# Linear attention with experts: the first chunks reordered, one expansion moved from GpSimd to VectorE, query rows requested earlier

## What was changed

The stream of TensorE for the first three chunks is written out by hand: the first scores stand before the second exponents, the third scores and second outputs before the first state product. Throwaway products of the identity are 15 in place of 13 at the start, and two more groups of two follow (each product is `keep_warm`'s, into bank 6, which nothing reads). The third decays are made on ScalarE and masked on GpSimd before the loop. VectorE, not GpSimd, expands the operands of the exponents for the second step in time, and copies the gate columns before it makes the low parts. The reciprocal of chunk 0 follows the weighting of chunk 2. The sync engine asks for query and key rows once the outputs that read the buffer are done, and only then waits for the output gate and the new state, in front of the other rows.

```diff
@@ -372,13 +372,14 @@
             def load(i):
 
                 n = i % 3
+                t = tile_of_step(i)
                 if i >= 3:
                     sp.wait_ge(o_done, i - 2)
+                sp.dma_start(qkT[n][0:QROWS].rearrange("p x n t -> p (x n t)"), qk_rows[t]).then_inc(qk_in[n], 16)
+                if i >= 3:
                     sp.wait_ge(eo_ready, i - 2)
                     if i - 3 < STATES:
                         sp.wait_ge(c_done, i - 2)
-                t = tile_of_step(i)
-                sp.dma_start(qkT[n][0:QROWS].rearrange("p x n t -> p (x n t)"), qk_rows[t]).then_inc(qk_in[n], 16)
                 sp.dma_start(kvo[n], kvo_rows[t]).then_inc(kvo_in[n], 16)
 
             def store(i):
@@ -533,11 +534,8 @@
 
             def expand_gates(c):
 
-                if c >= 2:
-                    pool.wait_ge(e_done, B * (c - 1))
+                pool.wait_ge(e_done, B * (c - 1))
                 pool.wait_ge(w_ready, B * (c - 1) + 1)
-                if c == 1:
-                    pool.wait_ge(exp_first, 2)
                 ch.step(g.tensor_tensor(exp_rows[c % 2][0:HD], split_gates[0:HD, c * P:(c + 1) * P].unsqueeze(1).broadcast_to([HD, H, P]),
                                         head_of[0:HD, :].unsqueeze(2).broadcast_to([HD, H, P]), ALU.mult))
                 g.tensor_tensor(exp_cols[c % 2][HD:P], split_gates[HD:P, c * P:(c + 1) * P].unsqueeze(1).broadcast_to([HD, B, P]),
@@ -571,6 +569,7 @@
             ch.step(g.memset(ph[KD[2][1]:P, 2, :], 0.0))
             ch.step(g.memset(ph[KD[2][1]:KD[2][1] + 1, 2, :], 1.0))
             pool.sem_inc(pads_ready, 1)
+            mask_decays(2)
             pool.wait_ge(g_ready, 1)
             for i in range(NT + 2):
                 c, b = ORDER[min(i, NT - 1)]
@@ -582,11 +581,11 @@
                         decay_state(i)
                 if i >= 2:
                     finish_x(i - 2)
-                if 0 < i and i + 1 < NT:
+                if 1 < i and i + 1 < NT:
                     mask_decays(i + 1)
                 if 1 <= i <= NT:
                     gate_times_den(i - 1)
-                if i < NT and b == 1 and c + 1 < C:
+                if B < i < NT and b == 1 and c + 1 < C:
                     expand_gates(c + 1)
                 if i == 2:
                     ch.step(g.memset(ones_bf[:, :], 1.0))
@@ -742,12 +741,13 @@
             high_parts(FIRST)
             decays(0)
             decays(1)
+            decays(2)
             act.wait_ge(g_rest, 1)
             s.activation(gr, gr, ACT.Exp).then_inc(g_exp, 1)
             s.activation(gf, gG, ACT.Exp).then_inc(g_exp, 1)
             high_parts(REST)
             for i in range(NT + 3):
-                if 0 < i and i + 1 < NT:
+                if 1 < i and i + 1 < NT:
                     decays(i + 1)
                 if i < NT:
                     out_gate(i)
@@ -928,11 +928,17 @@
                 for a in range(2):
                     v_.tensor_tensor(end_decay[:, a, :, :], eG_end.broadcast_to([BH, BH // 2, C]),
                                      pair[:, a, :].unsqueeze(2).broadcast_to([BH, BH // 2, C]), ALU.mult).then_inc(g_parts, 1)
-                low_parts(REST, 1).then_inc(exp_first, 1)
                 dve.wait_ge(g_tr, 1)
                 v_.tensor_copy(tdecay.rearrange("p a c h -> p (a c h)"), bank[6][:, 0:2 * C * BH])
                 v_.tensor_copy(sdecay.rearrange("p n c -> p (n c)"), bank[7][:, 0:BH // 2 * C]).then_inc(g_ready, 1)
-                dve.wait_ge(g_ready, 1)
+                low_parts(REST, 1).then_inc(exp_first, 1)
+                dve.wait_ge(exp_first, 2)
+                dve.wait_ge(g_high, 6)
+                dve.wait_ge(pads_ready, 4)
+                v_.tensor_tensor(exp_rows[1][0:HD], split_gates[0:HD, P:2 * P].unsqueeze(1).broadcast_to([HD, H, P]),
+                                 head_of[0:HD, :].unsqueeze(2).broadcast_to([HD, H, P]), ALU.mult)
+                v_.tensor_tensor(exp_cols[1][HD:P], split_gates[HD:P, P:2 * P].unsqueeze(1).broadcast_to([HD, B, P]),
+                                 batch_of[HD:P, :].unsqueeze(2).broadcast_to([HD, B, P]), ALU.mult).then_inc(exp_next, 1)
 
             def gate_reciprocal(i):
                 dve.wait_ge(w_ready, i + 1)
@@ -985,10 +991,12 @@
                     v_.tensor_copy(state[b], d).then_inc(state_ready, 1)
 
             for i in range(NT + 2):
-                if i >= 2:
+                if i >= 3:
                     gate_reciprocal(i - 2)
                 if i < NT:
                     weigh(i)
+                if i == 2:
+                    gate_reciprocal(0)
                 if i == 0:
                     rest_of_sources()
                 if 1 <= i <= NT:
@@ -1347,17 +1355,28 @@
                 last.then_inc(g_tr, 1)
 
             pe.wait_ge(consts, 1)
-            keep_warm(13, bank[6])
+            keep_warm(15, bank[6])
             exponents(0)
-            for i in range(NT + 3):
-                if i + 1 < NT:
+            scores(0)
+            exponents(1)
+            keep_warm(2, bank[6])
+            exponents(2)
+            keep_warm(2, bank[6])
+            scores(1)
+            outputs(0)
+            exponents(3)
+            gate_columns()
+            scores(2)
+            outputs(1)
+            for i in range(1, NT + 3):
+                if i >= 4 and i + 1 < NT:
                     exponents(i + 1)
-                if i < NT:
+                if i == 2:
+                    exponents(4)
+                if 3 <= i < NT:
                     scores(i)
-                if 1 <= i <= NT:
+                if 3 <= i <= NT:
                     outputs(i - 1)
-                if i == 1:
-                    gate_columns()
                 if 2 <= i <= STATES + 1:
                     pe.wait_ge(state_ready, i - 1)
                 if i >= 7 and (i - 3) % B == 0:
```

## What the kernel has to compute

```python
for t in range(S):
    m_new = np.maximum(f_gate[:, :, t] + m, i_gate[:, :, t])
    f_stab = np.exp(f_gate[:, :, t] + m - m_new)
    i_stab = np.exp(i_gate[:, :, t] - m_new)
    m = m_new
    C = f_stab[..., None, None] * C + i_stab[..., None, None] * np.einsum('bhd,bhe->bhde', vt, kt)
    n = f_stab[..., None] * n + i_stab[..., None] * kt
    h_tilde = np.einsum('bhde,bhe->bhd', C, qt)
    nq = np.einsum('bhd,bhd->bh', n, qt)[:, :, None]
    y[:, :, t] = sigmoid(o_gate) * h_tilde / np.maximum(np.abs(nq), 1.0)
x = y as (tokens, 320)
x = top-1 mixture of experts (w_gate, w1, w2)
out = soft mixture of experts (phi, w1, w2)
```

## Where the time went without the edit

| What | Value |
|---|---|
| median of three runs | 543.53 us |
| the profiled execution's own time | 541.98 us |
| its span on the core | 540.2 us |
| mean granted TensorE clock | 0.953 |
| busy: PE, PEld, DVE, ACT, POOL | 490.0, 415.7, 285.9, 196.3, 327.5 us |
| share of the chain that ended last: PE, POOL, issue, DVE, DMA | 47%, 16%, 14%, 11%, 9% |

### One profiled run, no edit

One profiled execution on the slowest core, in us unless ns is written; L12 is line 12 of the kernel. 1 busy time (PEld: TensorE's weight loads), 2 busy tenths in 40 slices (PEclk: granted clock), 3 DMA queues, 4 the chain that ended last, 5 costly groups with the idle time before them and its releaser, 6 DMA issues.

```text
span 540.2 us, 11228 instructions
## 1 busy us (share of the span) xinstructions
PE 490.0 (91%) x3957; PEld 415.7 (77%) x3957; DVE 285.9 (53%) x589; ACT 196.3 (36%) x427; POOL 327.5 (61%) x303
## 2 busy tenths in 40 slices
PE   6698999999984188999999999999999999999983
PEld 5587888888873077898989889898988988887231
DVE  7866777867784876633434444334344344334024
ACT  2544464545651402333233333233242323331013
POOL 3687878777696044569796978888098525112100
PEclk9778999989998579999999999999999999999997
DMA  8058788877930023345170505060091282106928
GB/s 226 5 166 273 268 278 254 260 245 222 304 129 36 2 71 112 99 132 218 55 247 25 226 25 227 13 239 13 27 397 33 95 345 71 53 4 259 353 108 291
DMA packets 26115, 86.51 MB, mean 160 GB/s; under 512 B 4032, under 2 KB 14384, under 8 KB 22608
## 3 DMA queue, kind: packets, MB, share of 16 engines
q1 hardware_dynamic: 19264, 75.06, 39.8%
q0 software_dynamic: 2480, 5.59, 4.0%
q10 hardware_dynamic: 4320, 5.15, 2.7%
HBM read 72.67 MB, written 8.37 MB: 150 GB/s over the span
## 4 chain that ended last, share of the span: by engine, by line
PE 47%; POOL 16%; issue 14%; DVE 11%; DMA 9%; ACT 1%; POOLq 0%; DVEq 0%; SPq 0%; ACTq 0%
DMA combine_slots<-gates,back_i 6%; PE bank L1434 5%; PE bank L1435 4%; PE bank L1436 4%; PE bank L1417 4%; PE bank L1418 4%; PE bank L1419 4%; PE bank L1445 3%; PE bank L1311 3%; DMA ys<-in_qk_columns_dram 3%; PE bank L1294 3%; POOL combine_slots L658 3%; POOL W_low L613 2%; DVE ys L948 2%; POOL hb L532 2%
## 5 line engine op out<-in xcount | busy, mean ns | idle before, releaser
L1434 PE MATMUL bank<-W_high,h_high 128*128 x248 | 79.5, 321 | 0.7 <-DVE h_low L1169 0.7
L646 POOL TENSOR_TENSOR W_high<-W,ones 128x3072 fp32r<-128x3072 f32 (+1 forms) x12 | 58.6, 4881 | 31.6 <-PE bank L1436 31.6
L1435 PE MATMUL bank<-W_high,h_low 128*128 x248 | 76.6, 309 | 0.0
L1436 PE MATMUL bank<-W_low,h_high 128*128 x248 | 76.5, 309 | 0.0
L613 POOL TENSOR_TENSOR W_low<-W,W_high 128x3072 fp32r<-128x3072 f32 (+1 forms) x12 | 75.1, 6262 | 0.9
L939 DVE RECIPROCAL hb<-hb 128x320 f32<-128x320 f32 x24 | 51.7, 2153 | 30.7 <-POOL hb L532 30.7
L828 ACT ACTIVATE h_high<-bank 128x512 fp32r<-128x512 f32 x62 | 33.7, 595 | 88.2 <-PE bank L1445 82.3
L658 POOL DMA_INDIRECT combine_slots<-gates,back_i x31 | 29.8, 961 | 54.7 <-ACT gates L808 25.7
L1154 DVE TENSOR_SCALAR hb<-bank 128x512 f32<-128x512 f32 x31 | 21.4, 691 | 77.5 <-PE bank L1421 77.5
L1417 PE MATMUL bank<-W_high,x_high 128*128 x124 | 51.9, 418 | 2.0 <-DVE x_high L1149 2.0
L1294 PE MATMUL bank<-ys 128*128 128x123 f32 (+2 forms) x384 | 50.2, 288 | 0.0
(11 more groups left out here) (270 smaller groups left out, 1069.5 us busy)
## 6 DMA issues: line engine op xcount, KB each, us to landing
W<-in_moe_w_w_dram SPq DMA_DIRECT2D x11, 1280.0 KB, 8.5
ys<-in_kvo_rows_dram SPq DMA_DIRECT2D x24, 484.0 KB, 5.7
ys<-in_qk_columns_dram SPq DMA_DIRECT2D x24, 448.0 KB, 4.7
W<-in_moe_w_w_dram SPq DMA_DIRECT2D x8, 1024.0 KB, 5.7
W<-in_moe_w_w_dram SPq DMA_DIRECT2D x2, 2560.0 KB
xs<-ys ACTq DMA_DIRECT2D x29, 160.0 KB
W<-in_moe_w_w_dram SPq DMA_DIRECT2D x9, 512.0 KB, 5.8
x_tokens<-xs SPq DMA_DIRECT2D x24, 160.0 KB, 5.2
```

Source lines behind the costliest of these rows:

```text
L646: g.tensor_tensor(W_high[:, columns(e % 2, part_)], w, ones[:, 0:1].broadcast_to(list(w.shape)), ALU.mult).then_inc(high_ready, 1)
L1434: mm(dst, h_high[:, kk, :], high, start=(kk == 0), stop=False)
L1435: mm(dst, h_low[:, kk, :], high, start=False, stop=False)
L1436: last = mm(dst, h_high[:, kk, :], w2_at(W_low, slot, kk), start=False, stop=(kk == NF - 1))
```

## Measured

Run time went down by 1.0%.

Over 20 runs of each, the changed kernel took a median of 538.51 us (537.16 to 547.82) and the kernel before 544.97 us (541.65 to 548.76); the ratio is 0.9899, with a 95% interval of 0.9873 to 0.9924, about 5.5 us (the ratio leaves out runs in a slower state: one of the changed kernel, 547.82 us). The forecast time was 539.8 us. The profiled execution of the changed kernel took 537.88 us.

What follows compares the result with a forecast made beforehand. A VectorE and GpSimd chain was taken to bound the first three chunks; a 2.4 us earlier fourth weighting and chunk 5 scores 3.8 us earlier, perhaps a little more from later waits, led to 539.8 us, range 537.0 to 543.2.

Steps and rivals of the forecast that it cites:

- GpSimd is freed of the expansion, so the finished rows come 2.2 us earlier: Chunk 0: with the exponents' expansion on VectorE instead of GpSimd, finished rows start at about 31.1 us, not 33.33.
- sum for VectorE: First chunks: copies done about 23.8 us, low parts 1.6, expansion 1.9, state copy at 27.7, weighting 1.2, reciprocal 2.15.
- the fourth weighting follows, 2.4 us earlier: After the finished rows and masks, the fourth weighting moves from 38.58 to about 36.2 us, a gain of 2.4 us.
- the wait for query rows of chunk 5 goes away: Rows asked for earlier no longer end the wait; chunk 5's scores start at about 43.9 us, not 47.73, 3.8 us earlier.
- TensorE has 5.6 us of work per chunk, so the lead stays: After chunk 5's scores: TensorE has some 5.6 us of work for each chunk, so the lead stays.
- in the first three chunks TensorE is not the limit, a chain of VectorE and GpSimd is: Opening reading of the first three chunks: a VectorE and GpSimd chain limits them, not TensorE by itself.
- The other side that was named: Transfers limit the loop, earlier chunks only wait longer, and another low-clock spell costs a microsecond: 544.5 us.

## Afterwards

### Why the prediction was right, and where its reasons were wrong

**The outcome was right.** 539.8 us was forecast, with 537.0 to 543.2 as the range; 538.51 us was measured. The direction and size held, the reasons only in part, and that the number came out is in good part luck: of the two steps that were to bring the gain, moving the expansion earned nothing that could be seen, and the earlier requests were not needed for it.

**The main cause.** The largest part of the gain came from what the prediction left out: six added throwaway products on TensorE. The changed kernel without them kept 0.4 of the 1.0% (ratio 0.9964), and the kernel before with nothing but them had about all of it (0.9886, with an interval 4.5 us wide). They act in two places. The first is followed row by row in the traces; in the second the effect is measured and its cause is open.

- *In the first chunks, by the clock.* Before, TensorE had waits of 1.27, 0.17 and 1.59 us between its products up to the scores of chunk 1 and fell from 2.4 to 1.2 GHz; those scores and the outputs of chunk 0 took 1.61 and 3.12 us. With the products in the waits the granted clock from 12 to 24 us was 1.00 in place of 0.86, and they took 1.16 and 1.98 us. The products for the gate columns stand behind these outputs on TensorE, and one of their operands behind the copy of the outputs on VectorE. Taking the products out of the changed kernel moved the weighting of chunk 2 by 2.2 us and the end of the recurrence by 2.4 us. The Trainium skill (TensorE: Matmul & The Clock Gate, Part 1) says that the slow clock is the default and that activity releases it; the traces agree in kind: behind these waits the scores and outputs took 2.08 and 3.63 us in the changed kernel without the added products.
- *Behind the recurrence, in a way that is not cleared up.* With six throwaway products put behind its recurrence, where they cost 1.0 us and can't touch the first chunks, the kernel before ran at 0.9935 (0.9906 to 0.9963). With six taken out at a like place, the changed kernel lost half of its gain (0.995, 0.9919 to 0.9982), with its recurrence unchanged (172.37 against 172.50 us). So the number of such products changes the time by some 3 us even where the start is the same. A stop of TensorE is the candidate: in four of ten profiled executions it stands still for 2.73 to 2.92 us near 416 us, behind VectorE, whose own release came 3 us late, and what follows the routing then takes 357 to 359 us and not 353 to 354. The single times of the changed kernel fit it: 13 of 20 lie between 537.16 and 538.88 us, none between there and 541.93, six between 541.93 and 543.03. That the products make it come less often is not shown, since each kernel has one profiled execution, and it can't be all: the kernel before with the new requests alone had the stop in the fastest of its ten executions (543.61 us), and the one with six products late had none in the slowest of its twelve (544.85 us).

The two parts can't be weighed against each other: their intervals are 0.25 to 0.7% wide to either side.

**The step "GpSimd is freed of the expansion, so the finished rows come 2.2 us earlier" failed.** They came 1.04 us earlier (32.29 against 33.33), and not for that reason: with the expansion put back on GpSimd they came at 32.00 and the kernel was as fast (0.9898). Work of VectorE now ran beside GpSimd's and made it longer: beside the low parts the two products in front of the first state product (L508) took 2.64 us in place of 1.43, and beside the expansion the two small operations on the denominators took 1.21 in place of 0.24 (L532) and 1.10 in place of 0.72 (L533). With the expansion on GpSimd only the latter two were short again, at 0.24 and 0.72. The terms of the sum for VectorE were short as well: the low parts took 2.1 us (1.6 forecast) and the expansion 2.35 (1.9), so the first state copy came at 28.51 us in place of 27.7. The Trainium skill (SBUF — State Buffer, "SBUF: two separate sides") says that VectorE, when it has two inputs in SBUF, and a GpSimd operation that reads SBUF share one port pair as an exclusive lock. The lengths agree with that: L532 started at 26.67 us and ended at 27.88, 0.11 us after the larger product of the expansion. No run here shows the lock itself.

**The step "the fourth weighting follows, 2.4 us earlier" was too large by a factor of two.** It came 1.31 us earlier (37.27 against 38.58), and 0.93 us later than before, at 39.51, in the changed kernel without the added products. With the throwaway products alone in the kernel before it came at 37.66, so they bring 0.92 of the 1.31 us by themselves. All the rest of the new order gave no earlier start without them; it needed the high clock.

**The step "the wait for query rows of chunk 5 goes away" held, its cause didn't.** Their scores started at 45.13 against 47.73 us, 2.6 us earlier (3.8 forecast). But asking for the rows out of order was not what did it: with the old order of requests the changed kernel had 2.8 us of such waits and still ended its recurrence at 172.42 us, and the new order alone in the kernel before measured 1.001. What counted in the traces was how late those scores were and whether the low clock followed. With the changed start and the old requests they waited 0.92 us and went on at 45.16 us at the high clock. With the throwaway products alone they waited 2.01 us and went on at 45.74 at the low clock (scores and outputs 1.94 and 3.52 us in place of 1.16 and 1.92), and the recurrence ended at 175.69 us. This is why, in the traces, a start that is 1.33 us ahead ends the recurrence 3.93 us ahead of the profile before, and it is the part that the new order of the first chunks has in it: 3.3 us between two profiled executions (175.69 and 172.42), which the measured times don't resolve.

**The step "TensorE has 5.6 us of work per chunk, so the lead stays" named the wrong engine.** The lead stayed, as the pace is the same in both, 5.6 us, and 7.45 where an expansion falls. But in the changed kernel the chain that ended last runs, from about 42 to 100 us, through the reciprocal and the weighting on VectorE and the products with the denominators on GpSimd. This is also why its second stretch at the low clock is slack: with six more products there the clock from 24 to 36 us rose from 0.69 to 0.89, and the recurrence ended within 0.1 us of the same time.

**The opening reading, "in the first three chunks TensorE is not the limit, a chain of VectorE and GpSimd is", holds for the kernel before only up to 26.6 us.** From there to the request for query rows at 39.92 us its chain runs through TensorE's products, at the low clock at first (3.56 us for the outputs of a chunk, 1.91 for the next ones), and then through the wait of 7.77 us. The forecast counted that clock in no term of its sum.

**The other side that was named** (later waits for transfers eat the lead) didn't come: the waits for query rows were absent in the changed kernel's trace, with the transfers at 0.87 of their time from 36 to 48 us.

**What stays open.** Why TensorE's release of the other two engines comes 3 us late near 416 us in some executions, whether the number of products ahead of it changes how often, and what else moves the single times. The Trainium skill (Runtime: NRT & Kernel Launch, Instruction fetch mechanics) says that an engine's program is fetched in blocks of 16 KiB, 256 instructions, while it runs. A late block at the edge could hold TensorE, and a shift of the program by some products would move the edge. But one of the four executions is of a kernel with all the added products, a late block behind the first transpositions doesn't explain why VectorE, which waits for products ahead of them, was late too, no view here shows the fetch, and it wasn't tried by itself.

### What to carry to other kernels

Fill an idle gap of TensorE with throwaway products only where another engine waits for the products right behind it: here that was worth 2.4 us in the trace at one place and nothing at another. Follow a lead from row to row through the whole trace, then compare with the times: when the end of the stage that was changed and the measured time disagree, as here (0.7 us against some 6 for the throwaway products alone), look at the single times for two clusters and at the unchanged code for a stop. Where a wait has no release in the profile, read in the code what the instruction waits for and look at that engine's rows: here the engine that seemed to stop for nothing was the last of three that were late. And before crediting a long change to its most visible part, take out the smallest part alone.

### What the runs showed of the hardware

- Waits of 1.27, 0.17 and 1.59 us between TensorE's products were followed by the low clock: without the added products the scores and outputs behind them took 2.08 and 3.63 us, in place of 1.16 and 1.98. The place where it falls differs between executions of the same code: in two others with the start of the kernel before, the exponents ahead of the wait that is 1.59 us here were slow already (1.22 and 1.19 us in place of 0.70). Nor does the length of the last gap alone decide it: of the four stops near 416 us, two (2.86 and 2.92 us) had products at the low clock behind them (0.63 us each), two (2.73 and 2.91 us) had none (0.39 us each).
- A wait of VectorE, ScalarE and TensorE in which TensorE's release of the other two came some 3 us late, at one place of the program, in 4 of 10 profiled executions. The added products stood hundreds of microseconds ahead of it.
- GpSimd's operations became up to five times as long (1.21 us in place of 0.24) while VectorE worked on two operands in SBUF.
- One profiled execution is a sample: with the same code up to there, two recurrences ended at 176.43 and 178.16 us.
